# A 128-byte table is allocated behind the buffers of the tokens in an attention and mixture-of-experts kernel

## What was changed

The table ecol (128 partitions x 4 x 8 fp32, 128 bytes in a partition) is allocated after act_b and no longer among the tables ahead of stage. Stage, XN, HT and act_b begin 128 bytes lower, at multiples of 512 bytes like W, W_mid and W_end. The buffers behind ecol's new place (sel and those after it) and those ahead of its old place stay where they were; eidx, tok, base and zero_i, and the buffers that share stage's and XN's room during the attention, move down by 128 bytes. No instruction, order or semaphore differs.

```diff
         gain = sb("gain", [P, HP])
-        ecol = sb("ecol", [P, GT, E])
         eidx = sb("eidx", [P, E])
...
         XN = sb("XN", [P, 2 * KC * GN], F32R)
         HT = sb("HT", [P, 2, 2, GN], F32R)
         act_b = sb("act_b", [P, 2, GN])
+        ecol = sb("ecol", [P, GT, E])
         xn = XN[:].rearrange("p (h c t) -> p h c t", h=2, c=KC)
```

## The computation

```python
def reference(...):
    # B=2, H=8, S=768, D=64; causal band of 96 keys + 8 global keys, fp32
    a = softmax(mask(q @ k.T / sqrt(D) + alibi))
    x = (a @ v).transpose(0, 2, 1, 3).reshape(B * S, H * D)      # 1536 x 512

    # dense gated block, d_ff = 1536
    xn = x / sqrt(mean(x * x) + 1e-6) * rms_g
    x = (silu(xn @ w_gate) * (xn @ w_val)) @ w_out                # 1536 x 512

    # 8 experts of width 1024, each token goes to its two best
    noisy = x @ g + log1p(exp(x @ n)) * noise
    for e in experts:
        for k in range(2):
            mask = top2[:, k] == e
            h = maximum(x[mask] @ w1[e], 0.0)
            out[mask] += weight[mask, k, None] * (h @ w2[e])
    return out                                                    # 1536 x 512, fp32
```

## Baseline

| what | value |
|---|---|
| time, median of 3 | 784.44 us (783.23 to 786.66) |
| the profiled execution | 783.9 us, span 782.0 us |
| TensorE (PE) busy | 758.8 us, 97% of the span |
| VectorE, ScalarE, GpSimd busy | 48%, 41%, 26% |
| granted TensorE clock, mean | 0.997 |
| 128x512 matmuls, line 513 (moving XN) | 864 |
| 128x512 matmuls, line 544 (stationary HT) | 432 |
| 128x512 matmuls, lines 1068 and 1110 (stationary XN) | 384 and 288 |
| 128x512 matmuls, lines 1076 and 1089, stationary W_end | 132 and 132 |
| the same, stationary HT | 12 and 12 |
| 128x256 matmuls, line 1047 (both operands in the weights' buffers) | 768 |
| instructions that touch the table ecol | 5, of 167 to 190 ns |

### Its profile

How to read it: one execution, slowest core, us unless ns; L and a number is a source line. 1 busy time by engine, 2 the same in 40 slices (tenths; PEclk the granted TensorE clock), 3 DMA queues, 4 the chain that set the end, 5 groups by cost and what they waited for, 6 DMA issues and landing times.

```text
span 782.0 us, 11550 instructions
## 1 busy us (share of the span) xinstructions
PE 758.8 (97%) x4218; PEld 613.9 (79%) x4218; DVE 375.7 (48%) x851; ACT 324.1 (41%) x637; POOL 205.7 (26%) x267
## 2 busy tenths in 40 slices
PE   7999999999999999999999999999999999999994
PEld 5666557887878887788888887798898989898883
DVE  5777866542625235343245662545253455454331
ACT  5788864333242223341135541444242444443321
POOL 5478830000000400003200234332243422242421
PEclk9999999999999999999999999999999999999998
DMA  8768405400010000100333365446164374655221
GB/s 187 209 170 273 116 3 164 152 10 1 1 54 1 2 0 1 54 1 0 108 106 126 93 178 106 121 116 180 23 188 107 99 196 125 162 158 140 46 51 23
DMA packets 76380, 75.30 MB, mean 96 GB/s; under 512 B 46302, under 2 KB 53982, under 8 KB 76320
## 3 DMA queue, kind: packets, MB, share of 16 engines
q1 hardware_dynamic: 68272, 61.64, 26.6%
q0 software_dynamic: 7760, 12.89, 8.8%
q10 hardware_dynamic: 288, 0.00, 0.0%
HBM read 62.32 MB, written 13.75 MB: 97 GB/s over the span
## 4 chain that ended last, share of the span: by engine, by line
PE 87%; DVE 5%; DMA 2%; SPq 2%; issue 1%; ACT 1%; POOL 1%; DVEq 0%; ACTq 0%
PE banks L513 26%; PE banks L544 13%; PE banks L1047 11%; PE banks L1068 10%; PE banks L1110 8%; PE banks L1076 4%; PE banks L1089 4%; PE banks L1722 2%; PE banks L1702 2%; PE banks L1687 1%; SPq L1530 1%; PE banks L1037 1%; DMA rawv<-in_v_dram 1%; DMA rawk<-in_k_dram 1%; PE banks L1668 1%
## 5 line engine op out<-in xcount | busy, mean ns | idle before, releaser
L513 PE MATMUL banks<-XN,W_mid 128*128 128x512 f32 x552 | 134.5, 396 | 0.0
L513 PEld LDWEIGHTS banks<-XN,W_mid 128*128 128x128 f32 x552 | 103.5, 188 | 25.5 <-issue 1.0
L406 POOL DMA_INDIRECT slots<-entry,slot_x x24 | 23.9, 996 | 268.3 <-DVE slot_x L835 261.9
L1068 PE MATMUL banks<-W_mid,XN 128*128 128x512 f32 x240 | 72.2, 399 | 0.0
L513 PE MATMUL banks<-XN,W 128*128 128x512 f32 x288 | 70.5, 397 | 0.0
L513 PEld LDWEIGHTS banks<-XN,W 128*128 128x128 f32 x288 | 53.4, 188 | 14.4 <-issue 2.0
L650 ACT ACTIVATE HT<-act_b 128x512 fp32r<-128x512 f32 x36 | 22.8, 634 | 94.4 <-DVE act_b L756 86.3
L1110 PE MATMUL banks<-W_mid,XN 128*128 128x512 f32 x180 | 56.5, 406 | 0.0
L1606 POOL TENSOR_TENSOR prob<-prob,rinv 128x512 f32<-128x512 f32 (+1 forms) x47 | 47.5, 1010 | 32.5 <-DVE rinv L1909 32.3
L754 DVE TENSOR_TENSOR act_b<-act_b,banks 128x512 f32<-128x512 f32 x36 | 24.7, 686 | 64.5 <-ACT act_b L643 61.4
L934 POOL DMA_INDIRECT out_dram<-xT x16 | 25.5, 1596 | 102.0 <-DVE xT L1249 83.1
(11 more groups left out here) (228 smaller groups left out, 1417.6 us busy)
## 6 DMA issues: line engine op xcount, KB each, us to landing
stage<-in_moe_w_dram SPq DMA_DIRECT2D x64, 512.0 KB, 3.9
rawv<-in_v_dram SPq DMA_DIRECT2D x16, 192.0 KB, 3.3
out_dram<-zrow SPq DMA_DIRECT2D x1, 3072.0 KB, 12.8
moe_rows<-xT SPq DMA_DIRECT2D x12, 256.0 KB, 2.5
rawq<-in_q_dram SPq DMA_DIRECT2D x14, 192.0 KB, 3.2
rawk<-in_k_dram SPq DMA_DIRECT2D x14, 192.0 KB, 3.8
stage<-in_moe_w_gate_dram SPq DMA_DIRECT2D x4, 512.0 KB, 3.6
stage<-in_moe_w_val_dram SPq DMA_DIRECT2D x4, 512.0 KB, 3.8
```

Source lines behind the costliest of these rows:

```text
L513: last = nc.tensor.matmul(bank[2 * kind + n % 2][:], up_weight(kind, hw, k, c), xn[:, hx, k, :], start=(m == 0 and k == 0), stop=(m == 2 a ...
L1068: last = nc.tensor.matmul(bank[5 + t][:], he_pair[:, k, hh, t * P:(t + 1) * P], w2_part(e, hw, k), start=(q == 1), stop=(q == 24))
```

## Forecast, written ahead of the run

TensorE was taken to bound the kernel from the dense block to the last expert. Gains of 5.6 us (dense block) and 2.2 us (experts) took 784.4 to 776.6 us, moved for doubt to 778.0 us, range 774.5 to 785.5.

## On the chip

Run time went down by 0.77%.

| | before | after |
|---|---|---|
| time, median of 5 runs each | 784.44 us (782.97 to 787.70) | 778.67 us (776.69 to 780.19) |
| ratio, 95% interval | | 0.9923 (0.9898 to 0.9949) |
| profiled execution, its span | 783.9 us, 782.0 us | 778.16 us, 776.3 us |

What follows compares the result with a forecast made beforehand.

Steps and rivals of the forecast that it cites:

- That addresses alone could speed up matmuls: In dense block and experts, matmuls whose operands have unlike remainders by 512 bytes were taken to cost some 4 ns more.
- The moving operand: In line 513 of the dense block, assumed to gain from alignment too, though never seen aligned there.
- The size in the dense block: Dense block, lines 513 and 544: 864 + 432 matmuls gain 4.3 ns each, 5.6 us.
- The size in the experts: Experts' down projections: 384 + 288 matmuls gain 3.3 ns each, 2.2 us.
- The attention: Attention, like transposes and the splitting of weights, was put at no change.
- The sum: Dense block 5.6 us and experts' down projections 2.2 us, all on the path: 784.4 - 7.8 is 776.6 us.
- The cut: Part taken off the whole gain for a hint resting on one group of 12 matmuls: 776.6 became 778.0 us.
- The strongest way to the other side: Reads of XN against W cost 2 ns more for each of 1,968 matmuls, 788.4 us; slower given 0.06.

## Afterwards

### Why the prediction was right, and what it missed

The forecast was 778.0 us, in a range of 774.5 to 785.5, and faster at 60%; 778.67 us was measured, 0.8% less than before. Direction and mechanism held. The closeness of the figure is in part luck: the gain in the matmuls was put too low, a loss in the attention was put at nothing, and the two offset each other.

**The main cause.** In the dense block a fp32r matmul of 128x512 runs at 226.7 ns instead of 233.3 when its stationary and its moving operand begin at the same remainder by 256 bytes. Before the change the weights lay at 128 and the tokens' buffers (XN with the tokens, HT with the hidden values) at 0 by that measure; the change made them alike, and the stages of dense block and experts lost 8.6 us. That it is the relation, and no better place of the tokens' buffers, was shown by moving the weights to the tokens' buffers instead: 226.7 ns and 774.67 us with XN and HT untouched. With XN alone put back off, where it is the moving operand, the up projections went back to 233 ns and the time from 778.67 to 784.52 us; with HT alone off, where it is the stationary one, the dense block's down projection went back to 232.5 ns, and the kernel took 782.18 us. With a distance of 256 bytes in place of 128 it was fast again, 778.58 us.

**That addresses alone could speed up matmuls** was read from one line of the profile before, 12 matmuls with their stationary operand in HT taking 2.80 us where the same instructions with it in W_end took 2.73 to 2.76. This was right: with HT moved the same 12 take 2.73 us. It was a thin basis, and it was the right place to look, since nothing but the address differed there. The moving operand was argued by analogy only, and the kernel with XN alone off showed that it pays as much.

**The size in the dense block was too small.** It was put at 4.3 ns for each of 1,296 matmuls, 5.6 us. The undisturbed rows gained 6.7 ns, and the stage from the first long row of dense matmuls to the experts' 7.25 us. Over all pieces of the chain at the two lines the gain is some 6 ns a matmul, 7.8 us. The comparison rows of before, 227.5 to 230 ns (12 matmuls of the experts' up projection at line 1076 in 2.73 to 2.76 us), were not yet clean: the same line had 2.76 us and has 2.72 now, with its own operands alike in both kernels, and with XN alone put back off it had 2.76 again. Why a line gains from a buffer that it does not read is not shown.

**The size in the experts was too large.** The down projections of the experts were put at 3.3 ns each for 672, 2.2 us; from the experts' first long row to the end the span lost 1.38 us. Single pieces gained between 0.01 us for 10 matmuls and 0.07 us for 18; all pieces of the chain at the two lines add up to 143.7 us before and 142.1 after, 2.3 ns a matmul. The fast pace is itself slower here: the up projections of single tiles, nearly all with like operands in both kernels, average 231 ns before and 230 after, not 226.7. The weights that arrive during that stage are a possible reason; this was not tried.

**The attention was put at nothing, and this step failed.** It became 2.9 us longer in the profile. The diff moved the landing buffers of q, k and v off a multiple of 256 bytes as well, and their loads, which come in pieces of 64 fp32 values or 256 bytes, landed later: those of v in 3.9 us and not 3.3, at equal packets and bytes. A dead gap of 128 bytes that puts them back gives 774.59 us with all else but four small tables as after the change, and the same gap in the kernel before costs it 0.29% (0.13% to 0.44%).
**The sum.** Forecast 5.6 + 2.2 = 7.8 us less, cut to 6.4 for doubt. Measured in the profile 7.25 + 1.38 - 2.93 = 5.7 us less, and 5.8 us between medians. The cut stood for doubt about the hint and not for the attention; that it met half of the attention's loss is luck. With the landing buffers left in place, like operands alone gave more: 10.1 us between medians with the weights moved to the tokens' buffers and 10.5 us with the gap, 8.1 and 7.8 us between the spans of the profiled executions.

**The strongest way to the other side**, that the new place would set reads of XN against reads of W, did not come about. What was feared there, both operands at the same remainder, is the fast case.

**The stated addresses were wrong in one respect.** The text took the weights to lie at multiples of 512 bytes; they lie 128 past one. For the matmuls this changed nothing, since only the distance counts. For the loads it hid the loss: taken at their stated places the landing buffers would have come onto a multiple of 256, and in truth they left one.

### What to carry to other kernels

Where matmuls bound a kernel and go back to back, compare their pace (length of a chain piece over its count) between lines of the same form, and where it differs by a few ns, compare the start addresses of stationary and moving operands by 256 bytes; a small table moved from one side to the other settles it without touching an instruction. Print the allocator's addresses rather than adding up sizes, and list everything that a move shifts: buffers that share the room in an earlier stage move as well. Here the best of both is the tokens' buffers alike with the weights and the landing buffers at a multiple of 256 bytes, which two of the kernels tried here had, at 774.6 and 774.7 us.

### What the runs showed of the hardware

- fp32r matmuls of 128x512, one after the other at the full granted clock: 226.7 ns (544 cycles of 2.4 GHz) when both operands have like remainders by 256 bytes, 233.3 ns (560 cycles) when they differ by 128. The full granted clock is that of the stretch from 130 to 440 us, 1.00 in every kernel. Differences of 0, 128 and 256 bytes were tried; 32 and 64 were not. Which reads get in each other's way inside TensorE is not shown; weight loads and matmuls do run beside each other (614.0 and 750.9 us busy in a span of 776.3). The Trainium skill, page "SBUF — State Buffer", section "Operand start alignment", says of itself that its rule is about legality and not speed, so it leaves room for this.
- It does not matter which operand is the odd one: XN moving and off gave 233.1 ns, HT stationary and off 232.5.
- 128x256 matmuls with both operands among the weights' buffers took 11.50 to 11.51 us for 96 before and after.
- Loads from DRAM in pieces of 256 bytes (those of v) landed in 3.3 us at a multiple of 256 bytes and in 3.8 to 4.1 us at 128 past one, 192 KB each, the first in three kernels and the second in five; the queue's packets took 26.6% to 26.8% of the engines' span in the three and 27.0% to 27.9% in the five. The loads of the experts' weights through stage, in rows of 2,048 and 4,096 bytes and moved by the change too, stayed at 3.9 us. Those of the dense block's gate weights through stage, in rows of 1,024 bytes, four in each kernel, went from 3.6 to 4.3 us with the change, but took 3.8 us with stage in its new place and the landing buffers put back, so no effect of stage's place is shown.
